# Head 1's preparation placed after head 0's score passes, and the last routing split in two phases

### What does this kernel compute?

```python
mask = q_bucket[:, :, :, None] == k_bucket[:, :, None, :]      # buckets: signs of q @ proj, k @ proj (6 bits)
attn = softmax(where(mask, q @ k.T / 8, -1e9)) ; attn_out = attn @ v
x = attn_out as [1536, 512]
h = x @ w_in                                                   # 512 -> 2048
g = where(h >= 1, h, where(h <= -1, 0, (h + 1) ** 2 / 4))
x = g @ w_out                                                  # 2048 -> 512
noisy = x @ w_gate + log1p(exp(x @ w_noise)) * noise           # 1536 x 8
top2 of noisy, weights = softmax of the two
out[token] = sum over the 2 experts: weight * (relu(x @ w1[e]) @ w2[e])
```

### What does the change do?

At the start: head 1's raw transposes move from step -9 to -5, its bit products from -6 to -4, its copies by four steps, the load of head 2 from -8 to -3; the 24 warming transposes at step -5 become 2 at each of four steps and 6 at each of two places in head 1's preparation; GpSimd's first weight subtraction waits for head 1's low halves.

At the end of the dense pair: the chunks' 12 token tiles become four routing phases of 4, 4, 2 and 2 tiles. `layer1` of m = 44 to 47 runs without `layer2` between; then `layer2` of 42 and 43, and then the last four inner tiles for one token tile after the other, with the routing of tiles 8 and 9 between. The gates of m = 44 to 47 stay in buffers of their own. The scatters of tiles 4 to 7 move from between the gates of the last chunk to behind its last gate.

```diff
+    FIRST_T = [CH * c for c in range(NCH)] + [NT - CH // 2]
+    TILES = [b - a for a, b in zip(FIRST_T, FIRST_T[1:] + [NT])]
+    NPH = len(TILES)
+    BY_TILE = NCH * NF - 4
+    END = FIRST_T[NPH - 2]
...
-                if (h := due(g, 24, 24, 20, 16, 18, 20)) is not None and h >= 2:
+                if (h := due(g, 24, 24, 15, 16, 18, 20)) is not None and h >= 2:
                     load_raw(h)
...
                     pool.wait_ge(s_win_hi, 16 * (i + 1))
+                    if i == 0:
+                        pool.wait_ge(s_lo_made, 4)
                     pool.wait_ge(win_in[i], 16)
                     rest(0, i * PIECE, PIECE).then_inc(s_win_split, 1)
...
-            for ch in range(1, NCH):
-                for f in range(F_XT, NF):
-                    glue(NF * ch + f)
-                    if f < F_XT + CH:
-                        scatter(CH * (ch - 1) + f - F_XT)
-                if ch + 1 < NCH:
-                    with pool.Fori(NF * (ch + 1), NF * (ch + 1) + F_XT) as m:
-                        glue(m)
+            for f in range(F_XT, NF):
+                glue(NF + f)
+                if f < F_XT + CH:
+                    scatter(f - F_XT)
+            with pool.Fori(2 * NF, NCH * NF - 1) as m:
+                glue(m)
...
             expert_hi(0, 0)
             expert_hi(0, 1)
-            pool.wait_ge(s_end_done, CH)
+            glue(NCH * NF - 1)
+            for t in range(CH, 2 * CH):
+                scatter(t)
             expert_hi(0, 2)
             expert_hi(0, 3)
-            for t in range(CH * (NCH - 1), NT):
+            for t in range(2 * CH, NT):
                 scatter(t)
...
-                if (h := due(g, 19, 15, 11, 13, 15, 18)) is not None:
+                if (h := due(g, 19, 11, 11, 13, 15, 18)) is not None:
                     raw_copy(h)
-                if (h := due(g, 17, 14, 10, 12, 14)) is not None:
+                if (h := due(g, 17, 10, 10, 12, 14)) is not None:
                     hi_copy(h, 0)
-                if (h := due(g, 16, 13, 9, 11, 13)) is not None:
+                if (h := due(g, 16, 9, 9, 11, 13)) is not None:
                     hi_copy(h, 1)
...
             end_copy(0)
+            r_copy(END)
+            r_copy(END + 1)
             end_copy(2)
-            for t in range(CH * (NCH - 1), NT):
-                r_copy(t)
-            softplus(NCH - 1)
+            softplus(NPH - 2)
+            r_copy(END + 2)
+            r_copy(END + 3)
+            softplus(NPH - 1)
...
+            end_copy(1)
             dve.wait_ge(raw_in[0][0], 16)
             dve.wait_ge(hi_in[0][0], 16)
             first_rest(0, QUARTER).then_inc(s_first_lo, 1)
-            choose(NCH - 1)
-            one_hots(NCH - 1)
-            positions(NCH - 1)
+            choose(NPH - 2)
+            one_hots(NPH - 2)
+            end_copy(3)
+            positions(NPH - 2)
+            choose(NPH - 1)
+            one_hots(NPH - 1)
+            positions(NPH - 1)
...
-                if (h := due(g, 17, 12, 10, 12, 14)) is not None:
+                if (h := due(g, 17, 10, 10, 12, 14)) is not None:
                     bits(h, 0)
...
-                if (h := due(g, 19, 15, 11, 13, 15, 18)) is not None:
+                if (h := due(g, 19, 11, 11, 13, 15, 18)) is not None:
                     raw_T(h)
                     if h == 0:
                         warm(8)
-                if (h := due(g, 16, 12, 10, 12, 14)) is not None:
+                    if h == 1:
+                        warm(6)
+                if (h := due(g, 16, 10, 10, 12, 14)) is not None:
                     bits(h, 1)
                     if h == 0:
                         warm(14)
-                if g == QT - 1 - LEAD:
-                    warm(24)
+                    if h == 1:
+                        warm(6)
+                if -LEAD + 1 <= g < QT - 1 - LEAD:
+                    warm(2)
...
+            def layer2_tile(m, x):
+                f = m % NF
+                y = ps_s[:, x * BANK:(x + 1) * BANK]
+                hi, lo = gates(gTh, m)[:, x * P:(x + 1) * P], gates(gTl, m)[:, x * P:(x + 1) * P]
+                pe.matmul(y, hi, wout_h[:, f, :], start=(f == 0), stop=False)
+                pe.matmul(y, hi, wout_l[:, f, :], start=False, stop=False)
+                pe_last[0] = pe.matmul(y, lo, wout_h[:, f, :], start=False, stop=(f == NF - 1))
+
+            def layer2_end(x, tiles):
+                for m in tiles:
+                    pe.wait_ge(s_gt_lo, m + 1)
+                    layer2_tile(m, x)
+                if m == NCH * NF - 1:
+                    pe_last[0].then_inc(s_end_done, 1)
...
-                if m >= 2:
+                if 2 <= m < BY_TILE:
                     layer2(m - 2)
-            layer2(NCH * NF - 2)
-            layer2(NCH * NF - 1)
-            END = CH * (NCH - 1)
-            for x in range(CH - 1):
-                r_T(END + x)
-            r_logits(END)
-            r_T(NT - 1)
-            for x in range(1, CH):
-                r_logits(END + x)
-            ranks(NCH - 1)
+            layer2(BY_TILE - 2)
+            layer2(BY_TILE - 1)
+            tiles = range(BY_TILE, NCH * NF)
+            layer2_end(0, tiles)
+            layer2_end(1, tiles)
+            r_T(END)
+            layer2_end(2, tiles[:2])
+            r_T(END + 1)
+            r_logits(END)
+            layer2_end(2, tiles[2:])
+            r_logits(END + 1)
+            layer2_end(3, tiles[:2])
+            r_T(END + 2)
+            layer2_end(3, tiles[2:])
+            r_logits(END + 2)
+            ranks(NPH - 2)
+            r_T(END + 3)
+            r_logits(END + 3)
+            ranks(NPH - 1)
```

More of the change, by code:

```diff
@@ L178, in build_program @@
         slot_of = mem("r_slot", C_, F32)
-        x2T_end = nc.alloc_sbuf_tensor_at("x2_T_end", [P, CH, KC, P], F32,
-                                          offset=first + T_AT + 3 * KC * BANK * 4)
+        x2T_end = nc.alloc_sbuf_tensor_at("x2_T_end", [P, CH, KC, P], F32, offset=first + T_AT)
         mem, _ = region(T_AT, T_AT + 2 * KC * BANK * 4)
@@ L364, in build_program, with phase_of, gates, route_at @@
         WARM = 60
-        logits = ps_o[:, 0:CH * 2 * NE].rearrange("p (t e) -> p t e", t=CH)
-        END_T = (ps_p, ps_b, ps_a, ps_p)
+        END_T = (ps_p, ps_a, ps_p, ps_a)
         block = ctx.enter_context(nc.Block())
+        def phase_of(t):
+            return max(c for c in range(NPH) if FIRST_T[c] <= t)
+        def gates(op, m):
+            if m < BY_TILE:
+                return op[:, m % 2, :]
+            return (xTh if op is gTh else xTl)[:, 1, m - BY_TILE, :]
+        def route_at(c):
+            return ps_b if c == NPH - 1 else ps_o
+        def logits_of(c):
+            return route_at(c)[:, 0:TILES[c] * 2 * NE].rearrange("p (t e) -> p t e", t=TILES[c])
         def due(g, ahead, *early):
@@ L641, in scatter @@
             def scatter(t):
-                pool.wait_ge(s_pos_made, t // CH + 1)
+                pool.wait_ge(s_pos_made, phase_of(t) + 1)
                 if t == 0:
@@ L820, in act_gate @@
                 act.wait_ge(s_gate_made, m + 1)
-                wait(act, s_l2_done, m - 1)
-                act.copy(gTh[:, m % 2, :], gate[:]).then_inc(s_gt_hi, 1)
+                if m < BY_TILE:
+                    wait(act, s_l2_done, m - 1)
+                act.copy(gates(gTh, m), gate[:]).then_inc(s_gt_hi, 1)
             def r_copy(t):
                 act.wait_ge(s_rt_ready, t + 1)
-                if t // CH < NCH - 1:
+                if t < END:
                     if t > 0:
@@ L830, in r_copy @@
                 else:
-                    to, ps = x2T_end[:, t % CH], END_T[t % CH]
+                    to, ps = x2T_end[:, t - END], END_T[t - END]
                 act.copy(to[:].rearrange("p c t -> p (c t)") if to is x2T else to.rearrange("p c t -> p (c t)"),
@@ L835, in softplus @@
             def softplus(c):
-                act.wait_ge(s_lg_ready, CH * (c + 1))
+                n = TILES[c]
+                act.wait_ge(s_lg_ready, FIRST_T[c] + n)
                 if c > 0:
                     act.wait_ge(s_diff_made, c)
-                act.activation(ez[:], logits[:, :, NE:], ACT.Exp).then_inc(s_exp_made, 1)
+                act.activation(ez[:, 0:n], logits_of(c)[:, :, NE:], ACT.Exp).then_inc(s_exp_made, 1)
                 act.wait_ge(s_exp_made, c + 1)
-                act.activation(nscale[:], ez[:], ACT.Ln, bias=1.0).then_inc(s_ln_made, 1)
+                act.activation(nscale[:, 0:n], ez[:, 0:n], ACT.Ln, bias=1.0).then_inc(s_ln_made, 1)
             def y_copy(ch):
@@ L866, in _ @@
             end_copy(0)
+            r_copy(END)
+            r_copy(END + 1)
             end_copy(2)
-            for t in range(CH * (NCH - 1), NT):
-                r_copy(t)
-            softplus(NCH - 1)
-            act.wait_ge(s_diff_made, NCH)
+            softplus(NPH - 2)
+            r_copy(END + 2)
+            r_copy(END + 3)
+            softplus(NPH - 1)
+            act.wait_ge(s_diff_made, NPH)
```

(94 more changed lines are left out.)

### What does the profiler show before the change?

How to read it: one execution, slowest core, us unless ns; L and a number is a source line. 1 busy time by engine, 2 the same in 40 slices (tenths; PEclk the granted TensorE clock), 3 DMA queues, 4 the chain that set the end, 5 groups by cost and what they waited for, 6 DMA issues and landing times.

```text
span 967.8 us, 12932 instructions
## 1 busy us (share of the span) xinstructions
PE 903.4 (93%) x4196; PEld 714.1 (74%) x4197; DVE 361.3 (37%) x618; ACT 338.4 (35%) x511; POOL 367.5 (38%) x265
## 2 busy tenths in 40 slices
PE   7899999999999999999999966999999999999960
PEld 6566767676668888878887855888888888888850
DVE  4667766776612233223323251222222222222234
ACT  2345565666444344334433320222222222222210
POOL 2003333310116722225312437800530755765554
PEclk8899999999999999999999987999999999999985
DMA  4235454522119799995000197811843879796657
GB/s 91 63 80 135 120 137 118 131 58 50 43 25 291 225 291 291 290 290 160 29 1 1 66 341 234 294 43 42 286 138 129 305 260 349 259 345 223 203 164 266
DMA packets 161710, 166.17 MB, mean 172 GB/s; under 512 B 47908, under 2 KB 117124, under 8 KB 161672
## 3 DMA queue, kind: packets, MB, share of 16 engines
q1 hardware_dynamic: 132856, 96.27, 33.4%
q0 software_dynamic: 19968, 54.53, 17.8%
q10 hardware_dynamic: 8848, 14.88, 4.4%
HBM read 110.45 MB, written 51.95 MB: 168 GB/s over the span
## 4 chain that ended last, share of the span: by engine, by line
PE 87%; POOL 3%; issue 3%; DVE 3%; DMA 2%; ACT 1%; POOLq 0%; ACTq 0%; SPq 0%; DVEq 0%
PE ps_scores L1436 15%; PE ps_po L1460 15%; PE ps_po L1264 12%; PE ps_scores L1252 7%; PE ps_scores L1324 4%; PE ps_scores L1326 4%; PE ps_ab L1311 4%; PE ps_scores L1325 4%; PE ps_ab L1310 4%; PE ps_ab L1309 4%; PE ps_scores L1236 4%; PE ps_scores L1445 3%; PE ps_ab L1219 2%; PE ps_po L1423 1%; PE ps_ab L1210 1%
## 5 line engine op out<-in xcount | busy, mean ns | idle before, releaser
L586 POOL TENSOR_TENSOR w_lo<-w_raw,w_hi 128x2048 fp32r<-128x2048 f32 (+1 forms) x47 | 180.1, 3834 | 151.6 <-DMA w_hi<-in_moe_w_dram 48.2
L1264 PE MATMUL ps_po<-probs,v_sums 128*128 128x258 f32 (+1 forms) x384 | 142.0, 493 | 1.6 <-ACT o_sums L788 1.6
L639 POOL TENSOR_TENSOR h_gate<-h_quad,h_over 128x512 f32<-128x512 f32 x48 | 61.7, 1286 | 157.0 <-ACT h_quad L817 156.7
L958 DVE TENSOR_REDUCE row_max<-ps_scores 128x1 f32<-128x768 f32 x96 | 91.6, 956 | 73.5 <-PE ps_scores L1236 73.2
L1264 PEld LDWEIGHTS ps_po<-probs,v_sums 128*128 128x128 f32 x384 | 67.7, 192 | 60.7 <-issue 55.8
L1173 DVE TENSOR_SCALAR h_relu<-ps_scores 128x512 f32<-128x512 f32 x27 | 18.7, 691 | 244.5 <-PE ps_scores L1436 244.5
L776 ACT ACTIVATE probs<-ps_scores 128x768 f32<-128x768 f32 x96 | 77.7, 809 | 90.0 <-PE ps_scores L1252 90.0
L618 POOL TENSOR_TENSOR X_T<-o_sums,row_rinv 64x512 f32<-64x512 f32 (+1 forms) x32 | 34.9, 1109 | 151.5 <-DMA row_rinv<-rr_dram 151.4
L1460 PE MATMUL ps_po<-w_hi,h_T_hi 128*128 x216 | 87.2, 404 | 0.0
L1436 PE MATMUL ps_scores<-w_hi,x_T_hi 128*128 x216 | 85.3, 395 | 1.6 <-DVE x_T_lo L1168 1.6
L1018 DVE TENSOR_TENSOR gT_lo<-h_gate,gT_hi 128x512 fp32r<-128x512 f32 x48 | 33.2, 692 | 142.1 <-ACT gT_hi L822 142.1
(11 more groups left out here) (172 smaller groups left out, 1503.8 us busy)
## 6 DMA issues: line engine op xcount, KB each, us to landing
w_raw<-in_moe_w_dram SPq DMA_DIRECT2D x32, 1024.0 KB, 7.5
w_hi<-in_moe_w_dram POOLq DMA_DIRECT2D x32, 1024.0 KB, 7.3
rows_dram<-zero_row SPq DMA_DIRECT2D x1, 26624.0 KB, 96.2
done_dram<-zero_row SPq DMA_DIRECT2D x1, 7936.0 KB, 123.4
x_rows<-rows_dram ACTq DMA_DIRECT2D x29, 256.0 KB, 4.4
done_dram<-y_rows ACTq DMA_DIRECT2D x27, 256.0 KB, 2.3
w_hi<-in_moe_w_in_dram POOLq DMA_DIRECT2D x8, 512.0 KB, 4.7
w_raw<-in_moe_w_in_dram SPq DMA_DIRECT2D x8, 512.0 KB, 3.9
```

Source lines behind the costliest of these rows:

```text
L586: return pool.tensor_tensor(w_lo[:, slot, bass.ds(at, n)], w_raw[:, slot, bass.ds(at, n)], w_hi[:, slot, bass.ds(at, n)].bitcast(F32), ALU ...
L958: dve.reduce_max(mx[:, h % 2, t:t + 1], s_bank(s), AX_X).then_inc(s_max_made, 1)
L1264: ins = pe.matmul(ps_po[:, at:end], VS[:, n % 2, c, :], Pf[:, g % 3, at:end], start=(c == 0), stop=(c == QT - 1))
```

### What were the times without the change?

| | us |
|---|---|
| median of 3 runs | 964.54 |
| lowest, highest | 962.47, 965.38 |
| profiled execution: time | 969.54 |
| profiled execution: span | 967.8 |
| TensorE busy in the span | 903.4 (93%) |
| VectorE / ScalarE / GpSimd busy | 361.3 / 338.4 / 367.5 |
| mean granted TensorE clock | 0.965 |

### What was expected?

Waits leading straight to TensorE work without slack, at the attention start and after the routing, were taken as the bound: 964.5 - 4.6 (start) - 5 (routing) = 955; expected 955.0 us, range 949.5 to 960.5.

### Did it help?

The edit hardly moved the run time (+0.42%).

The changed kernel takes 968.71 us (median of 6 runs, 967.55 to 970.91), the kernel before 963.92 us beside it (6 runs, 961.76 to 965.69). The ratio is 1.0042, with a 95% interval of 1.0025 to 1.0059: slower by 0.42%, where 1% faster was forecast. The profiled execution of the kernel before took 969.54 us, 5.6 us over its own median, so the two traces cannot be subtracted span from span; the profiled execution of the changed kernel took 967.55 us and its span is 965.8 us.

A forecast was written before the change was run, and what follows sets the result against it.

The forecast's parts named there:

- only four of eight issues: After the last routing: two of the last four tiles scattered from about 571, fewer scatter issues left, 5.1 us saved.
- The start: Attention start: 2.7 us from moving head 1's preparation, 1.9 us from keeping GpSimd off k_lo, about 4.6 us saved.
- The routing without the meeting: Last routing to first expert block: fewer scatters left and earlier weight loads, less gate and tile costs, about 5 us saved.
- 1.8 us for the last gate: Last layer-1 tiles without layer-2 work between: gates about 4.1 us each in series, TensorE may wait some 1.8 us.
- inserted transposes and logits: End of the dense pair: they cost the last tile 2 to 3 us, most of it paid after it before.
- The landing: Last scatter's landing, 7 us before: earlier weight loads should shorten it by 1 to 3 us.
- The feared way: Moved scatters of tiles 4 to 7 fill GpSimd and DMA queues, landing 10 us late: about 970 us; slower 0.04.

The follow-up runs named there:

- routing alone: The changed kernel with the edits of the start taken back: 972.97 us, ratio 1.0077 (1.0054 to 1.0101) to the kernel before.

### Why was the prediction wrong?

**The main cause.** The new routing lets GpSimd finish its scatters while VectorE is still making the block tables, which say where each expert's blocks begin and end. GpSimd goes straight on to three subtractions (13.40 us) that make low halves of the first expert's weights, and one table instruction of VectorE, tab_hend, which took 0.16 us before, then takes 14.04 us and ends with them. Everything of the first expert block waits for the tables. With only these subtractions held until VectorE was through with the routing, tables included, the changed kernel took 954.64 us against 964.60 of the kernel before (ratio 0.9901, 0.9878 to 0.9924), where as it stands it has 1.0042 (1.0025 to 1.0059). The difference of the ratios, 1.41%, is 13.6 us; the first expert matmul moved by 13.1 us, from 599.67 to 586.57. With the first subtraction left where it was and only the other two held, tab_hend took 5.16 us and the kernel 959.13 us.

**How the 14 us become 13.** The rows of the first block were asked for at 589.32 us instead of 581.59, 7.7 us later. Then TensorE ran its 60 warming transposes, filler that also waits for the tables, until 597.67, though the rows need only 2.8 us (581.59 to 584.42 with all three subtractions held): another 5.5 us. That the warming is the second part was seen with one subtraction left early: the rows were asked for 0.9 us sooner than with none early, and the first expert matmul came 4.5 us later.

**The step that failed.** The prediction went from the last scatter straight to the first expert matmul: "only four of eight issues (1.3 us each) are left behind the last routing: 5.1 us saved". It left out the tables, which were off that path before the change: they were ready at 579.9, and the rows landed at 591.5. It never asked what GpSimd does once its scatters are over. Before, its subtractions began 2.2 us after VectorE's last routing instruction (585.47 against 583.26); the change brings them 10.7 us forward and the tables only 5.5. The saving that was counted on did this itself: with four issues fewer behind the last routing, the last scatter starts 0.39 us before tab_hend (573.78 against 574.17) instead of 4.78 us after it (584.47 against 579.69), and the subtractions follow the last scatter. The same prediction counted such a meeting at the start, where k_lo, the low half of head 1's k, took 2.85 us beside a GpSimd subtraction, and did not look for it where the change made a new one.

The Trainium skill states a rule that bears on this ("SBUF — State Buffer", "Who interferes with whom"): a VectorE instruction contends with GpSimd for a shared pair of SBUF ports if it runs in a two-port mode, which a tensor_scalar such as tab_hend can enter, or if it reads two SBUF inputs while GpSimd reads SBUF; in the first case "Whoever issues first gets the shared pair for the whole instruction; the other **fully blocks**". The trace agrees that tab_hend is blocked and not slowed: it ends at 588.21 by the chain, beside the subtractions' 588.17. It goes further in one point: tab_hend stayed blocked through three GpSimd instructions of some 4.5 us each, not one. And it does not show the order of the rule: by the records tab_hend starts 0.60 us before the first subtraction (574.17 against 574.77). That the subtractions cause the 14 us is shown by the runs; that they do it through the ports is not.

**The start: right in the mechanism.** Forecast were 4.6 us, 2.7 from placing head 1's transposes and bit products behind head 0's score passes, so that the first transposed scores come earlier, and 1.9 from keeping a GpSimd subtraction off k_lo. The trace has 2.70 us (24.18 to 21.48) and 1.89 us (2.85 to 0.96). The edits of the start alone made the kernel 3.7 us faster (ratio 0.9962, 0.9948 to 0.9976, which is 2.3 to 5.0 us), so 4.6 is not refuted. Between the traces the first layer-1 matmul moved by more, from 290.32 to 282.44 us with the start alone; but that trace of the kernel before is of an execution 5.6 us over the median, and another trace with the old start has 288.43. Why traces show 6 to 8 us where the medians show 3.7 is open.

**The routing without the meeting: right in size, in part by luck.** From the start alone to the whole change with the subtractions held, the time falls from 960.85 to 954.64 us, 6.2 us, where 5 were forecast. The gross saving of 5.1 us is there: counted from tab_hend, the last scatter moved by 5.2 us, from 4.80 us after it (576.77 against 571.97) to 0.38 us before it (574.56 against 574.94). But tab_hend itself came 3.0 us later, so the last scatter was issued only 2.2 us earlier. Against this the forecast had set 1.8 us for the last gate, and taken most of the 2 to 3 us of inserted transposes and logits as paid before the change too. The landing took 6.09 us instead of 6.35, where 1 to 3 us were hoped for. The first expert matmul came at 586.57 instead of 589.48. What filled the sum was not forecast: the first 24 expert matmuls took 5.75 us instead of 7.57. Their granted clock was 1.00 (586.57 to 592.30) where with the start alone it was 0.51 in the first 4 us (589.5 to 593.5); TensorE had stood still for 0.42 us behind the warming instead of 5.81.

**The gates.** The forecast had the last gates of the dense pair following each other every 4.1 us, with TensorE waiting 1.8 us for the last one. The trace of the changed kernel shows 4.10 us, and a wait of 1.20 us ahead of the layer-2 work at 550.12 us.

**The feared way.** The forecast's way to a slower kernel was the scatters of tiles 4 to 7 filling the DMA queues, with rows landing up to 10 us late and a time of about 970 us. They did not land late: with the subtractions held the rows landed at 580.65, against 583.12 with the start alone and the old routing. The measured 968.71 us lies near that figure by chance; the kernel became slower by another way.

### What carries over to other kernels?

When a change makes an engine free earlier, look up what that engine starts next and what then runs beside it. A long GpSimd instruction on SBUF tiles moved next to a short VectorE instruction on SBUF tiles can cost its whole length, and several in a row the sum of theirs (here 5.16 us with one, 14.04 with three). Hold work that is off the path behind the short chain that is on it: here a wait that put the subtractions 4.3 us later was worth 13.6 us. Filler such as warming transposes that waits for an event becomes part of the path when the event comes late.

### What did the runs show of the hardware?

- One VectorE instruction on 128 x 8 elements took 0.16, 5.16 or 14.04 us, according to whether no, one or three GpSimd subtractions of 128 x 2048 elements ran beside it. It did not get in between two of them.
- Not every VectorE instruction is held: with the subtractions held until the routing was done, x_T_lo, which reads PSUM and SBUF, took 0.69 us from 585.74 us, in the middle of the three subtractions (579.10 to 592.70), and 0.68 us at 594.02, with none beside it.
- The instruction just before tab_hend, on 128 x 1 elements (tab_last, 0.14 us), had run while GpSimd was issuing its last scatter; whether it could be blocked in the same way was not tried. Issuing a scatter may hold such instructions too: with the subtractions held, r_done_row (128 x 8 elements) took 0.42 us instead of 0.16 and ended at 575.50, as the issue of the last scatter did (575.53). If so, tab_hend may have been held by the scatter before the first subtraction began; no run tested it.
- TensorE stood nearly still from 574.0 to 588.3 us of the changed kernel at a granted clock of 0.50 (the level of 1.2 GHz). The length of such a pause does not set how long the 60 warming transposes behind it take: 8.19, 8.77 and 8.74 us after pauses of some 5.6 us (kernel before, subtractions held, start alone), 9.50 after 10.56 us (one subtraction early), 9.34 and 8.14 after 19.45 us (changed kernel, routing alone).
